# Block 0's attention: mask written into the PSUM banks by TensorE, exponential straight from the banks, q and k loaded first

### What is the reference?

```python
# 4 batches, 8 heads, 768 positions, head size 64
for c in range(nc):
    ...
    scores = scale * np.matmul(q_c, k_full.transpose(0, 1, 3, 2))
    scores = scores - np.max(scores, axis=-1, keepdims=True)
    a = np.exp(scores)
    a = a / (np.sum(a, axis=-1, keepdims=True) + 1e-09)
    out[:, :, c_start:c_end] = np.matmul(a, v_full)
...
h = x @ w_in                       # (3072, 512) @ (512, 2048)
r = np.maximum(h, 0.0)
g = s * (r * r) + b
x = g @ w_out
...
g = x @ w_gate                     # (3072, 512) @ (512, 1536)
silu = g * (1.0 / (1.0 + np.exp(-g)))
val = x @ w_val
return silu * val @ w_out
```

### What was edited?

TensorE writes the mask into each pair's banks with a matmul of the identity and the mask, both cast to the fast 4-byte format, and the scores are accumulated on it. VectorE takes the maximum out of the banks and scales it by -1/8; ScalarE reads the banks and takes the exponential with that as its bias, in eight activations of 96 columns to a pair. GpSimd's subtraction and VectorE's mask addition are gone for block 0. The loads of q and k of all four pairs go first, ident and the mask are loaded from ScalarE's queue, and the order of the work is another on all engines. Three short stretches of matmuls on zeros (`idle_work`) are added. The masking constant becomes a power of two. The other blocks' attention stays as it is, with its semaphore counts moved.

```diff
@@ -28,7 +28,7 @@
 NB = BATCH * SEQ // TB
 NT = TB // P
 NPAIR = HEADS // 2
-MASKED = -1.0e30
+MASKED = -2.0 ** 100
 SCALE = 1.0 / HD ** 0.5
 EPS = 1e-9
 
@@ -94,6 +94,8 @@
                 first_q = sb("first_q", [P, NPAIR, TB], F32, first)
                 first_k = sb("first_k", [P, NPAIR, NG * GK], F32, first)
                 first_v = sb("first_v", [GK, NPAIR, 2, NG, HD], F32, first)
+                first_mask = sb("first_mask", [P, SK], F32R, first)
+                first_ident = sb("first_ident", [P, P], F32R, first)
 
             w_lo = sb("w_lo", [P, N1, PIECE], F32R, one)
             w_hi = sb("w_hi", [P, N1, PIECE], F32R, one)
...
@@ -307,16 +313,12 @@
                 cols = slice(half * SK, half * SK + SK)
                 sp.dma_start(mask[:, cols], mask_in[:, cols]).then_inc(mask_in_sem[half], 16)
 
-            first_qk(0)
-            load_mask(1)
+            for pair in range(NPAIR):
+                first_qk(pair)
+            first_v_load(0)
             load_piece(0)
-            first_qk(1)
-            first_qk(2)
-            sp.dma_start(ident[:, :], ident_in).then_inc(ident_in_sem, 16)
-            first_v_load(0)
-            first_qk(3)
+            first_v_load(1)
             load_piece(1)
-            first_v_load(1)
             load_piece(2)
             first_v_load(2)
             first_v_load(3)
@@ -372,13 +374,6 @@
                 nc.gpsimd.tensor_tensor(piece("lo", n), stage[:, n % STAGES, :],
                                         piece("hi", n).bitcast(F32), ALU.subtract).then_inc(w_ready, 1)
 
-            def first_subtract(pair):
-                pool.wait_ge(max_ready, pair + 1)
-                scores = s_of(0, pair).rearrange("p (g k) -> p g k", k=GK)
-                nc.gpsimd.tensor_tensor(scores, scores,
-                                        row_max[:, pair % 2, :].unsqueeze(2).to_broadcast([P, 2 * NPACK, GK]),
-                                        ALU.subtract).then_inc(shifted, 1)
-
             def first_normalise(pair):
                 pool.wait_ge(sum_ready, 3 * pair + 3)
                 probs = s_of(0, pair).rearrange("p (g k) -> p g k", k=GK)
@@ -386,15 +381,11 @@
                                         row_inv[:, pair % 2, :].unsqueeze(2).to_broadcast([P, 2 * NPACK, GK]),
                                         ALU.mult).then_inc(first_probs_ready, 1)
 
-            split_weight(0)
-            first_subtract(0)
-            first_subtract(1)
             for pair in range(NPAIR):
                 first_normalise(pair)
-                if pair + 2 < NPAIR:
-                    first_subtract(pair + 2)
-                    split_weight(pair + 1)
-            for n in range(NPAIR - 1, N1):
+                if pair == 2:
+                    split_weight(0)
+            for n in range(1, N1):
                 split_weight(n)
 
             def part(half, i, n=1):
@@ -478,7 +469,7 @@
 
         @block.tensor
         def _(pe):
-            def scores(n, banks):
+            def scores(n, banks, on_mask=False):
 
                 if n < NPAIR:
                     pe.wait_ge(first_qk_in[n], 32)
@@ -492,7 +483,7 @@
                                 banks[half * GQ:(half + 1) * GQ, head, pack * GK:(pack + 1) * GK],
                                 q_of(n)[head * HD:(head + 1) * HD, g * GQ:(g + 1) * GQ],
                                 k_of(n)[head * HD:(head + 1) * HD, g * GK:(g + 1) * GK],
-                                start=True, stop=True)
+                                start=not on_mask, stop=True, skip_group_check=on_mask)
                 last.then_inc(scores_ready, 1)
 
             def transposes(n, banks):
@@ -623,20 +614,41 @@
                 if k == DK - 1:
                     last.then_inc(h_ready, 1)
 
+            def put_mask(pair):
+
+                pe.wait_ge(first_mask_ready, 2)
+                for head in range(2):
+                    nc.tensor.matmul(first_ps[pair][:, head, 0:SK], first_ident[:, :], first_mask[:, :],
+                                     start=True, stop=False, skip_group_check=True)
+
+            def idle_work(n, bank):
+
+                for _ in range(n):
+                    nc.tensor.matmul(bank[:, 0:2 * P], x_raw[:, 0, 0:P], x_raw[:, 0, 0:2 * P], start=True, stop=True)
+
+            pe.wait_ge(zeros_ready, 1)
+            idle_work(4, first_ps[3][:, 1, :])
             for pair in range(NPAIR):
-                scores(pair, first_ps[pair])
+                put_mask(pair)
+                scores(pair, first_ps[pair], True)
+                if pair == 1:
+                    idle_work(2, first_ps[3][:, 1, :])
             pe.wait_ge(ident_in_sem, 16)
             transposes(0, first_ps[0])
             outputs(0, first_ps[0][:, 0, :])
-            for pair in range(1, NPAIR):
-                transposes(pair, first_ps[pair])
-                first_tile(0, pair - 1)
-                if pair == NPAIR - 1:
-                    for k in range(NPAIR - 1):
-                        first_tile(1, k)
-                outputs(pair, first_ps[pair][:, 0, :])
-            first_tile(0, NPAIR - 1)
-            first_tile(1, NPAIR - 1)
+            idle_work(2, first_ps[0][:, 1, :])
+            transposes(1, first_ps[1])
+            transposes(2, first_ps[2])
+            outputs(1, first_ps[1][:, 0, :])
+            transposes(3, first_ps[3])
+            outputs(2, first_ps[2][:, 0, :])
+            for k in range(2):
+                for f in range(2):
+                    first_tile(f, k)
+            outputs(3, first_ps[3][:, 0, :])
+            for k in range(2, NPAIR):
+                for f in range(2):
+                    first_tile(f, k)
             for t in range(NB):
                 mlp1_block(t, t < NB - 1)
             for n in range(NSTEP):
@@ -657,9 +669,18 @@
                 nc.scalar.copy(piece("hi", n), stage[:, n % STAGES, :]).then_inc(w_hi_ready, 1)
 
             def exp(n):
-                act.wait_ge(shifted, n + 1)
+                act.wait_ge(shifted, n - NPAIR + 1)
                 scores = s_of(n // NPAIR, n % NPAIR)
                 nc.scalar.activation(scores, scores, ACT.Exp, scale=SCALE).then_inc(exp_ready, 1)
+
+            def first_exp(pair):
+
+                act.wait_ge(first_shift_ready, pair + 1)
+                for i in range(2 * NPACK):
+                    cols = slice(i % NPACK * GK, i % NPACK * GK + GK)
+                    last = nc.scalar.activation(s_of(0, pair)[:, i * GK:(i + 1) * GK], first_ps[pair][:, i // NPACK, cols],
+                                                ACT.Exp, bias=row_max[:, pair % 2, i:i + 1], scale=SCALE)
+                last.then_inc(exp_ready, 1)
 
             def take_pt(n, banks):
                 act.wait_ge(pt_ready, n + 1)
@@ -758,18 +779,28 @@
                 act.wait_ge(y_free, DK * t + 2 * DK)
                 act.dma_start(x2[t], y_sb[:, :]).then_inc(stored, 16)
 
+            act.dma_start(ident[:, :], ident_in).then_inc(ident_in_sem, 16)
+            act.dma_start(mask[:, SK:2 * SK], mask_in[:, SK:2 * SK]).then_inc(mask_in_sem[1], 16)
             act.sem_inc(y_free, DK)
             act.sem_inc(stored, 16)
+            act.wait_ge(ident_in_sem, 16)
+            nc.scalar.copy(first_ident[:, :], ident[:, :]).then_inc(first_mask_ready, 1)
+            act.wait_ge(mask_in_sem[1], 16)
+            nc.scalar.copy(first_mask[:, :], mask[:, SK:2 * SK]).then_inc(first_mask_ready, 1)
+            for pair in range(3):
+                first_exp(pair)
+            take_pt(0, first_ps[0])
             split_weight(0)
-            exp(0)
-            exp(1)
-            for pair in range(NPAIR):
+            first_exp(3)
+            split_weight(1)
+            for pair in range(1, NPAIR):
                 take_pt(pair, first_ps[pair])
-                if pair + 2 < NPAIR:
-                    exp(pair + 2)
-                    split_weight(pair + 1)
-                first_split(pair)
-            for n in range(NPAIR - 1, EARLY):
+                if pair == 1:
+                    split_weight(2)
+                first_split(pair - 1)
+            split_weight(3)
+            first_split(NPAIR - 1)
+            for n in range(NPAIR, EARLY):
                 split_weight(n)
             for t in range(NB):
                 mlp1_block(t, t < NB - 1, SPLIT_FIRST if t == 0 else SPLIT_NONE)
@@ -831,8 +862,7 @@
             def take_scores(n, banks):
                 dve.wait_ge(scores_ready, n + 1)
 
-                if n >= NPAIR:
-                    dve.wait_ge(pt_ready, n)
+                dve.wait_ge(pt_ready, n)
                 at = MASK_AT[n // NPAIR % 3] * GK
                 nc.vector.tensor_tensor(s_of(n // NPAIR, n % NPAIR).rearrange("p (h c) -> p h c", h=2),
                                         banks[:, :, 0:SK],
@@ -840,11 +870,11 @@
                                         ALU.add).then_inc(scores_taken, 1)
 
             def find_max(n):
-                dve.wait_ge(scores_taken, n + 1)
```

(35 more changed lines are left out.)

### What does the profiler show before the change?

The page is one execution under the profiler, slowest core; times in us unless marked ns, Lnnn a source line. Parts: engine busy times, 40 slices in busy tenths (PEclk is TensorE's granted clock), DMA queues, the critical chain, the costliest instruction groups (busy, mean ns, idle before and its releaser), DMA issues.

```text
span 1212.1 us, 16538 instructions
## 1 busy us (share of the span) xinstructions
PE 1163.6 (96%) x6408; PEld 948.1 (78%) x6408; DVE 679.0 (56%) x883; ACT 480.6 (40%) x729; POOL 485.2 (40%) x344
## 2 busy tenths in 40 slices
PE   4899999999999999999997999997999997999998
PEld 3688888888888888888886788776888876888887
DVE  5444443444343434342264777776777779777775
ACT  3455443443353344444454333344333333333331
POOL 4454000000000000010238777868777786777761
PEclk8899999999999999999998999998999998999999
DMA  8344111121121121110202311111231112311101
GB/s 236 97 122 137 69 40 35 49 92 35 36 71 47 58 70 36 45 57 35 87 1 88 122 52 53 52 53 54 90 123 56 59 40 68 105 53 52 53 18 70
DMA packets 28588, 82.26 MB, mean 68 GB/s; under 512 B 3296, under 2 KB 3680, under 8 KB 27744
## 3 DMA queue, kind: packets, MB, share of 16 engines
q1 hardware_dynamic: 27648, 74.92, 19.7%
q10 hardware_dynamic: 864, 6.29, 1.3%
HBM read 68.62 MB, written 12.58 MB: 67 GB/s over the span
## 4 chain that ended last, share of the span: by engine, by line
PE 87%; issue 4%; POOL 3%; DVE 2%; ACT 2%; DMA 1%; SPq 0%; DVEq 0%; POOLq 0%; ACTq 0%
PE ps L594 8%; PE ps L597 8%; PE ps L596 8%; PE ps L548 7%; PE ps L523 7%; PE ps L525 7%; PE ps L524 7%; PE ps L549 7%; PE ps L550 7%; PE ps L613 5%; PE ps L615 5%; PE ps L614 5%; PE ps L516 2%; PE ps L504 2%; PE ps L491 1%
## 5 line engine op out<-in xcount | busy, mean ns | idle before, releaser
L412 POOL TENSOR_TENSOR s_part<-stage 128x256 f32<-128x256 f32 x36 | 39.7, 1102 | 421.2 <-DMA stage<-w 418.8
L956 DVE TENSOR_TENSOR c_half<-ps,c_half 128x512 f32<-128x512 f32 x180 | 123.7, 687 | 76.0 <-PE ps L597 45.1
L913 DVE TENSOR_SCALAR hid<-hid,sb_col 128x512 f32<-128x512 f32 x96 | 55.6, 579 | 197.4 <-ACT hid L735 197.4
L548 PE MATMUL ps<-hid_hi,w_hi 128*128 128x512 f32 x384 | 154.5, 402 | 3.9 <-DVE hid_lo L921 3.9
L523 PE MATMUL ps<-x_hi,w_hi 128*128 128x512 f32 x384 | 153.4, 399 | 1.5 <-DVE x_lo L880 1.5
L549 PE MATMUL ps<-hid_lo,w_hi 128*128 128x512 f32 x384 | 150.8, 393 | 0.0
L525 PE MATMUL ps<-x_hi,w_lo 128*128 128x512 f32 x384 | 150.6, 392 | 0.0
L524 PE MATMUL ps<-x_lo,w_hi 128*128 128x512 f32 x384 | 150.4, 392 | 0.0
L550 PE MATMUL ps<-hid_hi,w_lo 128*128 128x512 f32 x384 | 150.3, 391 | 0.0
L733 ACT ACTIVATE hid<-ps 128x512 f32<-128x512 f32 x96 | 57.2, 596 | 196.6 <-PE ps L525 196.6
L613 PE MATMUL ps<-wo_hi,m_hi 128*128 128x512 f32 x288 | 113.7, 395 | 9.1 <-DVE m_lo L977 9.1
(11 more groups left out here) (99 smaller groups left out, 2230.0 us busy)
## 6 DMA issues: line engine op xcount, KB each, us to landing
stage<-w SPq DMA_DIRECT2D x54, 512.0 KB, 3.6
stage<-w SPq DMA_DIRECT2D x32, 256.0 KB, 2.7
k_sb<-k_t SPq DMA_DIRECT2D x20, 384.0 KB, 3.4
v_sb<-v_t SPq DMA_DIRECT2D x20, 384.0 KB, 3.4
x_scratch<-y_sb ACTq DMA_DIRECT2D x6, 1024.0 KB, 3.9
x_in<-x_scratch SPq DMA_DIRECT2D x6, 1024.0 KB, 7.7
out<-acc SPq DMA_DIRECT2D x24, 256.0 KB, 2.0
q_sb<-q_t SPq DMA_DIRECT2D x20, 256.0 KB, 2.7
```

Of the source, the lines that this page charges most:

```text
L548: nc.tensor.matmul(y_ps[d], hi, hid_hi[:, f % 4, :], start=(f == 0), stop=False)
```

### How long did it take before?

| what | value |
|---|---|
| time, median of 3 runs | 1211.25 us (1210.82 to 1212.82) |
| the profiled execution | 1213.96 us, its span 1212.1 us |
| PE busy | 1163.6 us, 96% of the span |
| DVE, ACT, POOL busy | 679.0, 480.6, 485.2 us |
| chain that ended last | PE 87%, issue 4%, POOL 3%, DVE 2%, ACT 2%, DMA 1% |
| PE busy tenths, first 8 of 40 slices | 4 8 9 9 9 9 9 9 |
| granted TensorE clock in tenths, first 8 slices | 8 8 9 9 9 9 9 9 |
| moved in the first slice | 236 GB/s |

### What happened to the run time?

Faster: a run takes 0.83% less time than it did.

The changed kernel takes 1201.51 us (median of 4 runs, 1199.70 to 1203.63), against 1211.03 us (median of 4 runs) for the kernel before on the same chip: ratio 0.9917, 95% interval 0.9900 to 0.9935. It is faster by 9.5 us, where 6.3 us were forecast. The profiled execution took 1201.89 us, its span 1199.9 us.

What follows compares the result with a forecast made beforehand. TensorE's waits for block 0's attention bound the first 50 us, TensorE's own work the rest. The terms 4.8 - 1.4 + 2.9 gave 6.3 us, so 1205.0 us, between 1201.5 and 1209.0; faster 0.90.

Steps and rivals of the forecast that it cites:

- What bounded the start: First 50 us: TensorE waits for block 0's small attention, then bounds the program, so an earlier start is kept almost whole.
- 4.8 us for the earlier `x_hi` of the last pair of heads: Block 0's start, played through by engine: the last pair's x_hi starts near 36.5 us, not at 41.28, gaining 4.8 us.
- a pair's chain shorter by 0.9 us: Block 0's attention: mask addition and subtraction go, mask matmuls, scaling and longer exponential come; each pair's chain shortens about 0.9 us.
- a weight split of 1.26 us: GpSimd's queue no longer holds a weight split (1.26 us, which waited for ScalarE's half) between two pairs.
- 3 us of loads: The last pair's q and k no longer stand behind 0.72 MB of ident, weights and v: some 3 us.
- a low clock as a risk: The gain shrinks if TensorE's granted clock stays low through the tiles; no size given.
- The term of 1.4 us: Six more tile matmuls stand behind the last pair's x_hi, at 0.23 us each: minus 1.4 us.
- The term of 2.9 us: Earlier weight loads leave 1 us of TensorE's 3.9 us wait for hid_lo: 2.9 us gained.
- 1.7 was forecast: ScalarE, block 0: a pair's exponential in eight pieces takes 1.7 us against 0.84 before.
- more than 0.21 us: The gain shrinks if the 32 short exponentials on ScalarE cost more than 0.21 us each.
- 0.7 was forecast: Block 0: the added tiny scaling of each pair's maxima was estimated at 0.7 us with its waits.

### Why was the prediction wrong in size, and where?

**What bounded the start: right in kind.** The forecast said that TensorE waits in the first 50 us and works nearly without a break behind them, so that a gain at the start is kept. Take the scores of block 1's second pair as a landmark, at 67.25 us before and 57.48 after. Up to it TensorE stood idle for 21.6 us before and 9.6 us after, and of the 9.8 us won at that place the medians keep 9.5. The 9.6 us flatter the change, since 7.7 us of TensorE's work there is on zeros. Without these matmuls the landmark was at 54.35 us, with 12.7 us idle and 41.6 us busy, against 45.7 us busy before: TensorE waited less, and it also worked faster (see the granted clock below).

**The term that failed: 4.8 us for the earlier `x_hi` of the last pair of heads. It was 9.83 us (41.28 to 31.45).** This `x_hi` is the high part of x that the last tiles at the start wait for. The forecast named three parts: a pair's chain shorter by 0.9 us, a weight split of 1.26 us that no longer stands between two pairs in GpSimd's list, and 3 us of loads. They add up to 5.2 us, and how they become 4.8 it does not say. The runs show no gain from the arithmetic or the loads; the order of the work in the engines' lists was worth far more than 1.26 us.

- The arithmetic is no cause of the gain that the runs can show. With the new order and the old arithmetic the kernel took 1203.19 us (ratio 0.9929 to the kernel before, interval 0.9907 to 0.9950), the whole change 0.9917 (0.9900 to 0.9935); the last `x_hi` was at 31.13 us, no later than with the change. With the new arithmetic in the old order it took 1213.75 us (ratio 1.0021, 1.0006 to 1.0035).
- The loads gave no 3 us. With weights and v put back between q and k the changed kernel took 1202.37 us against 1201.51, and the last `x_hi` was at 28.66 us. In the kernel before the last scores did wait for k, until 14.81 us, but TensorE's next work, the first pair's transposes, came at 16.30 us for inputs that were ready at 15.43, so that load held the chain by 0.9 us at most. In the changed kernel the last scores ran at 14.35 us: TensorE's list held them, since its first mask matmul waited for the mask until 7.27 us and mask and zero matmuls stand between the scores.
- The main cause is the order of the work in the engines' lists: with it and the old arithmetic the kernel kept a ratio of 0.9929, without it and with the new arithmetic 1.0021. Of the 9.83 us, 1.1 were there at the first pair's transposes (16.30 to 15.18 us); 8.4 came between these and the last pair's transposes (34.43 to 24.96), and 0.4 behind them. In the kernel before the pairs went round like this (chain of waits):

```profile
16.37 1.81 PE ps L504 x8
...
18.20 1.01 ACT pt_sb L668
19.21 0.74 ACT y_sb L662
19.96 0.52 ACT w_hi L657
...
20.54 1.26 POOL w_lo L372
21.80 1.44 POOL y_sb L385
...
23.29 1.96 PE ps L504 x8
...
25.27 1.01 ACT pt_sb L668
26.28 0.74 ACT hid L662
27.02 0.52 ACT w_hi L657
...
27.60 1.27 POOL w_lo L372
28.87 1.44 POOL y_sb L385
...
30.35 1.09 PE ps L504 x8
```

Read it as a ring. TensorE transposes pair 0; ScalarE copies that out of the banks, and only then comes, in its list, the exponential of pair 2 and a weight's high part; GpSimd's list has the low part of that weight ahead of the normalisation of pair 1, though pair 1 had been ready for long (its 1/sum was there at 17.5 us); TensorE's next transposes wait for it. One turn is 16.37 to 23.29, the next 23.29 to 30.35: 7 us for each pair. The forecast counted the 1.26 us split and mentioned that it waited for ScalarE, but did not price the turn: copy, exponential, high part, low part. In the changed kernel the three exponentials stand ahead of the first copy, and GpSimd's first weight split stands behind the third normalisation:

```profile
13.48 1.47 POOL L380 TENSOR_TENSOR s_sb<-s_sb,row_inv 128x768 f32<-128x768 f32 x1 [13.04 <-DVE row_inv L895]
...
16.48 1.47 POOL L380 TENSOR_TENSOR y_sb<-y_sb,row_inv 128x768 f32<-128x768 f32 x1 [1.53 <-DVE row_inv L895]
...
19.35 1.47 POOL L380 TENSOR_TENSOR y_sb<-y_sb,row_inv 128x768 f32<-128x768 f32 x1 [1.40 <-DVE row_inv L895]
```

A pair is normalised every 3 us, and each waits for its own sum alone (timeline of the kernel after, GpSimd); the last one starts at 22.39 us, where it started at 30.26. With the lists of ScalarE, GpSimd and VectorE put back alone, in the changed kernel with the loads of before, the ring was there again, with a turn of 7.8 us, and the kernel took 1211.28 us, ratio 0.9988 (0.9977 to 0.9999). The trace puts that loss on ScalarE's and GpSimd's lists; the three were not tried one by one.

- The new lists fit each other, and the forecast had no term for that. TensorE's list of before has a tile of the MLP ahead of each pair's outputs, and the tile needs the high and low part of the x of the pair before. With that list put back alone (the other lists new, no matmuls on zeros, the loads of before) the kernel took 1216.38 us, ratio 1.0035 (1.0021 to 1.0049), with a ring of its own of 7.0 us a pair. It is not a ring of the kernel before. There `x_hi` was made ahead of the next pair's copy, and the tile did not wait; ScalarE's new list has it behind that copy. Timelines, the kernel before and then this one:

```profile
20.46 0.59 ACT L682 CAST x_hi<-ps 128x512 fp32r<-128x512 f32 x1
...
24.88 0.78 PE L523 MATMUL ps<-x_hi,w_hi 128*128 128x512 f32 x1
```

```profile
22.64 0.58 ACT L698 CAST x_hi<-ps 128x512 fp32r<-128x512 f32 x1
...
24.09 0.76 PE L516 MATMUL ps<-x_hi,w_hi 128*128 128x512 f32 x1 [2.92 <-DVE x_lo L905]
```

- TensorE's new list takes that wait away: the transposes of pairs 1, 2 and 3 and the outputs of 1 and 2 stand ahead of every tile. What its old list would cost beside a ScalarE list that makes `x_hi` ahead of the next copy was not tried.
- The marks are read from one execution each, and they scatter, but not enough to blur this: the last `x_hi` was at 28.66 to 31.45 us in the four kernels with the new order in all lists, and at 40.89 to 44.55 us in the four with some or all lists of before.

**The granted clock.** The forecast named a low clock as a risk; a higher one came with the new order and is part of the gain. In the kernel before the granted clock was 0.50 in 24 to 28 and in 32 to 36 us, that is the 1.2 GHz level, after stretches in which TensorE worked 1.1 to 2.0 us of 4; after the change it was 1.00 from 24 to 48 us. The same transposes took 1.94 us at the one and 1.08 at the other, the outputs 1.98 and 1.15, a tile matmul 0.43 and 0.23 in the chain. Summed over the slow rows of the old chain between 23.29 us and 41.28 us (two of the transposes, one of the outputs, five tile matmuls) this is about 3.5 us, an estimate from these differences. It was not produced by the matmuls on zeros: without them the kernel took 1200.83 us (ratio 0.9906), with the clock at 1.00 from 24 us on; and where the lists of before on ScalarE, GpSimd and VectorE stood beside them, with a wait of 6.2 us between two pairs' transposes, the clock was 0.50 in 28 to 32 us all the same. How much the clock is worth by itself, apart from the order, was not isolated.

**The term of 1.4 us, lost to six more tile matmuls behind the last `x_hi`: nothing.** From the last `x_hi` to the end of the last of these tiles it took 3.09 us before (41.28 to 44.37) and 3.08 us after (31.45 to 34.53). TensorE ran the six other matmuls, of the third pair's rows, while ScalarE and VectorE split the last ones.

**The term of 2.9 us for TensorE's wait for `hid_lo`: 2.0 us.** The wait went from 3.9 to 1.9 us. The forecast took 4.43 us as the time that ScalarE stands for a weight piece; that row of the chain is the transfer, and ScalarE stood for 2.43 us of it. After the change it stood for 1.07 us at that place, and what was left of TensorE's wait came from VectorE's list, which has a subtraction of 1.32 us ahead of `hid_lo`, though `hid_hi` was done at 37.96 us. So the first product with `hid_hi` started 11.85 us earlier (52.03 to 40.18), which is 9.83 + 0 + 2.0, to the rounding.

**Given back later: about 2 us.** No term foresaw it. Timeline of ScalarE in the kernel after:

```profile
46.98 0.62 ACT L669 CAST w_hi<-stage 128x512 fp32r<-128x512 f32 x1 [2.22 <-DMA stage<-w]
47.51 0.61 ACT L762 CAST hid_hi<-hid 128x512 fp32r<-128x512 f32 x1
48.03 1.00 ACT L689 COPY pt_sb<-ps 96x1024 f32<-96x1024 f32 x1
```

ScalarE waits 2.22 us for a weight piece, the copy of block 1's first probabilities stands behind it in the list, and TensorE waits 2.08 us for that copy. At the scores of block 1's second pair 9.8 us are left (67.25 against 57.48 in the two chains), and the medians differ by 9.5. The same wait of ScalarE for a piece (2.43 us) stood before the change at 49.47 us and hit `hid_hi`; it moved to another victim and did not go.

**Small sizes.** The eight short exponentials took 1.96 us, where 1.7 was forecast against 0.84 for one. The forecast had the gain shrink if one costs more than 0.21 us; as an eighth of the 1.96 us one cost 0.245 (single records are 0.33 to 0.40 us long and overlap), and the gain was larger than forecast all the same. By the Trainium skill (VectorE: DVE Perf Modes, "The TRN2 errata"), a ScalarE instruction costs a fixed 172 cycles with its source in PSUM or 224 in SBUF and one cycle for each element at 1.2 GHz; as an estimate from that page, eight of 96 from PSUM are 1.79 us and one of 768 from SBUF 0.83 us. The traces agree for the single one (0.84) and are 0.17 us above it for the eight. The scaling of the maxima took 0.17 us for three pairs and 0.72 for the last, where 0.7 was forecast for each with its waits.

### What carries over to other kernels?

When several engines pass pieces of a pipeline to each other, follow one turn of the chain through every list that it crosses and price the turn, not the operation that is removed: here two large operations for each pair went, at the price of an exponential 1.1 us longer, with no gain that shows, and reordered lists gave 0.8%. Lists that are written to fit each other are tested together: each half of this order alone gave nothing (ratios 0.9988 and 1.0035), and a mixture of an old and a new list can have a ring that neither kernel has, so it does not tell what the old list cost. Ahead of a forecast, look whether the work that will come earlier was held by its input or by the list of its engine.

### What did the runs show of the hardware?

- The lists bind as written. In the kernel before GpSimd stood for 3.3 and 2.9 us for a high part from ScalarE, each time with a normalisation behind it in its list whose input was there. The Trainium skill (TensorE: Matmul & The Clock Gate, "Architectural detail: the array is 16× 32×32, not 1× 128×128") says that ScalarE's and VectorE's queues are strictly first in, first out and that TensorE pulls only weight loads ahead. The trace agrees for ScalarE: in the kernel after it stood for 2.22 us for a weight piece, to 46.98 us, while the copy behind it in the list had its input from 44.24 us.
- A tiny VectorE operation can last as long as GpSimd's operation beside it. The scalings of 128x8 elements at the start took 0.17 us where GpSimd had nothing under way or was within 0.01 us of its end. The six that began beside a GpSimd operation took 0.68 to 0.86 us, and each ended 0.03 us behind the end of that operation (before at 12.96, 16.58, 20.98 and 28.04 us, after at 17.26 and 21.34 us).
- The three stretches of matmuls on zeros changed nothing that the time shows (ratio 0.9917 with them, 0.9906 without). The second and the third took 1.9 and 2.0 us, in front of pair 2's mask and of pair 1's transposes, and that was no loss that could be measured either.
- Landing times of the same load vary: with one list of loads the last k released its scores at 13.48, 13.82 and 17.09 us in three kernels' traces.
